# Decays of q applied to the attention result as VectorE takes it out of PSUM, with loads moved

### What does this kernel compute?

```python
gamma = 1.0 - 2.0 ** (-5.0 - np.arange(H))
for t in range(S):
    state = gamma * state + outer(k[:, :, t], v[:, :, t])
    y[:, :, t] = q[:, :, t] @ state / sqrt(64)
x = y with heads side by side                       # (2, 768, 512)
theta = x @ w_theta
u = x + w_tok_r @ (x * cos(theta)) + w_tok_i @ (x * sin(theta))
x = u + relu(u @ w_ch)
h = gelu_tanh(x @ w_in)                             # two halves, u and v
out = x + (u * (w_sg @ layer_norm(v) + b_sg)) @ w_out
```

### What was edited?

q is no longer multiplied by its decays. PE reads it as it was loaded, from three input slots instead of two, and the slot comes free when the outputs of its chunk are done. The result is multiplied by `ydec` as DVE takes it out of PSUM into `x`. ACT then rounds `x` out of SBUF into `xh`, where it read PSUM before, and its second copy is gone. On POOL `scale_q` is gone, and the low parts of the first two token weights are formed in iterations 11 and 12 instead of 3 and 4. In the DVE's queue the low part of x now comes behind the `imaginary` of an earlier chunk. The load of q's decays no longer stands first in ACT's DMA queue, the first two token weights are loaded behind the chunk of index 3 instead of 2, and the bias is loaded behind the mixes. The first theta waits for its weight rows one at a time.

```diff
...
@@ -34,7 +34,7 @@
     ROUND = float(3 << 22)
     EPS = 1e-6
 
-    IN_SLOTS, STAGE, RING, AHEAD = 2, 4, 5, 3
+    IN_SLOTS, Q_SLOTS, STAGE, RING, AHEAD = 2, 3, 4, 5, 3
     WARM, WARM_COLS = 5, 256
     SPARE = 5
 
@@ -117,15 +117,14 @@
 
         EARLY = 2
         a1 = Region(at_ring + EARLY * 2 * S * 4, at_stage)
-        q_in = a1.take("q_in", [P, IN_SLOTS, PAIRS * P])
+        q_in = a1.take("q_in", [P, Q_SLOTS, PAIRS * P])
         kT_in = a1.take("kT_in", [P, IN_SLOTS, PAIRS * P])
         k_in = a1.take("k_in", [P, IN_SLOTS, D])
         v_in = a1.take("v_in", [P, IN_SLOTS, D])
         a2 = Region(at_tok + PRE * 2 * S * 4, at_small)
-        qs = a2.take("qs", [P, 2, PAIRS, P])
         am = a2.take("am", [P, 2, 2, PAIRS, P])
+        ks = a2.take("ks", [P, 2, D])
         YDEAD = (a2.offset - at_tok) // (2 * S * 4)
-        ks = a2.take("ks", [P, 2, D])
         st = a2.take("st", [P, 2, PAIRS, HD])
         xh = a2.take("xh", [P, 2, D], F32R)
         xl = a2.take("xl", [P, 2, D], F32R)
...
@@ -440,12 +438,14 @@
 
         @block.sync
         def _(sp):
-            def load_scores(i):
+            def load_q(i):
+                if i >= Q_SLOTS:
+                    sp.wait_ge(y_done, i - Q_SLOTS + 1)
+                sp.dma_start(q_in[:, i % Q_SLOTS, :], qT[i // CHUNKS, i % CHUNKS]).then_inc(q_arrived[i % Q_SLOTS], 16)
+
+            def load_kT(i):
                 b, c, slot = i // CHUNKS, i % CHUNKS, i % IN_SLOTS
                 before = i - IN_SLOTS + 1
-                if before > 0:
-                    sp.wait_ge(q_ready, before)
-                sp.dma_start(q_in[:, slot, :], qT[b, c]).then_inc(q_arrived[slot], 16)
                 if before > 0:
                     sp.wait_ge(scores_done, before)
                 sp.dma_start(kT_in[:, slot, :], kT[b, c]).then_inc(kT_arrived[slot], 16)
@@ -470,24 +470,32 @@
                     sp.dma_start(buffer(buf)[:, col:col + cols], src).then_inc(arrived, 16)
                     col += cols
 
-            load_scores(0)
+            load_q(0)
+            load_kT(0)
             sp.dma_start(v_in[:, 0, :], v[0, 0]).then_inc(v_arrived[0], 16)
-            load_scores(1)
+            load_q(1)
+            load_kT(1)
             load_values(1)
-            for n in range(DT):
+            for n in range(2):
                 load_weight(n)
-            for i in range(IN_SLOTS, NCH):
-                load_scores(i)
+            load_q(2)
+            for n in range(2, DT):
+                load_weight(n)
+            load_kT(2)
+            load_values(2)
+            for i in range(3, NCH):
+                load_q(i)
+                load_kT(i)
                 load_values(i)
-                if i == IN_SLOTS:
+                if i == 3:
                     for n in range(DT, DT + PRE):
                         load_weight(n)
-                    sp.dma_start(bias[:, :], b_sg).then_inc(late_in, 16)
             for n in range(DT + PRE, len(loads)):
                 load_weight(n)
                 if n == stage_index["weight", first["in_v"]]:
                     sp.wait_ge(bank_full, phases[MIXES - 1].full0 + DT)
                     sp.dma_start(grow[:, :], g_row).then_inc(grow_in, 16)
+                    sp.dma_start(bias[:, :], b_sg).then_inc(late_in, 16)
             for p in phases:
                 if p.name == "out":
                     for n in range(p.n_banks):
...
@@ -511,7 +522,7 @@
                         for r in range(2):
                             rs = slice(r * HD, (r + 1) * HD)
                             mm = pe.matmul(banks[r][:, p * P:(p + 1) * P], kT_in[rs, slot, p * P:(p + 1) * P],
-                                           qs[rs, i % 2, p, :], start=True, stop=True)
+                                           queries(i, rs, p), start=True, stop=True)
                         continue
                     for half in range(2):
                         for r in range(2):
...
@@ -542,7 +553,6 @@
 
                 if i >= 1:
                     pe.wait_ge(x_stored, i)
-                    pe.wait_ge(xh_ready, i)
                 if i % CHUNKS == 0:
                     return
                 pe.wait_ge(state_ready, i - i // CHUNKS)
...
@@ -578,11 +588,11 @@
             def theta(i):
                 pe.wait_ge(xh_ready, i + 1)
                 pe.wait_ge(xl_ready, i + 1)
-                if i == 0:
-                    pe.wait_ge(wtheta_ready, DT)
                 if i >= 2:
                     pe.wait_ge(frac_ready, i - 1)
                 for m in range(DT):
+                    if i == 0:
+                        pe.wait_ge(wtheta_ready, m + 1)
                     hi, lo = xh[:, i % 2, m * P:(m + 1) * P], xl[:, i % 2, m * P:(m + 1) * P]
                     for n, (a, w) in enumerate(((hi, wtheta_hi), (hi, wtheta_lo), (lo, wtheta_hi))):
                         mm = pe.matmul(bank_theta[i % 2][:, :], a, w[:, m, :], start=(m == 0 and n == 0),
...
@@ -707,23 +716,21 @@
 
         @block.scalar
         def _(act):
-            act.dma_start(qdec[:, :, :], q_decay).then_inc(qdec_in, 16)
             act.dma_start(table[:, :], tables).then_inc(tables_in, 16)
             act.dma_start(k_in[:, 0, :], k[0, 0]).then_inc(k_arrived[0], 16)
+            act.dma_start(ydec[:, :, :, :], y_decay).then_inc(ydec_in, 16)
             act.dma_start(ident[:, :], identity).then_inc(ident_in, 16)
 
             def round_wtheta(n):
                 act.wait_ge(stage_in[n], 16)
                 act.activation(wtheta_hi[:, n, :], stage[:, n, 0:D], ACT.Copy).then_inc(wtheta_hi_ready, 1)
 
-            def store_x(i):
-                y = ypair[:, :, 0:2 * P].rearrange("p r (j t) -> p r j t", j=2)
-                act.wait_ge(y_done, i + 1)
+            def round_x(i):
+                act.wait_ge(x_stored, i + 1)
                 if i >= 2:
                     act.wait_ge(theta_done, i - 1)
-                act.activation(xh[:, i % 2, :].rearrange("p (j r t) -> p r j t", r=2, j=2), y, ACT.Copy).then_inc(xh_ready, 1)
-                act.activation(x[:, :, i * P:(i + 1) * P].rearrange("p (j r) t -> p r j t", r=2), y,
-                               ACT.Copy).then_inc(x_stored, 1)
+                act.activation(xh[:, i % 2, :].rearrange("p (m t) -> p m t", m=DT), x[:, :, i * P:(i + 1) * P],
+                               ACT.Copy).then_inc(xh_ready, 1)
 
             def store_xn(i):
                 act.wait_ge(xn_done, i + 1)
@@ -819,7 +826,7 @@
 
             for i in range(NCH + 2):
                 if 1 <= i <= NCH:
-                    store_x(i - 1)
+                    round_x(i - 1)
                 if i < 2:
                     round_wtheta(2 * i)
                     round_wtheta(2 * i + 1)
@@ -831,8 +838,8 @@
                     cosine(i - 3)
                 if i >= 2:
                     to_whole(i - 2)
-                if 3 <= i < 3 + PRE:
-                    split_weight(i - 3)
+                if 4 <= i < 4 + PRE:
+                    split_weight(i - 4)
                 if i == NCH - 2:
                     for r in range(EARLY):
                         split(r)
@@ -923,6 +930,14 @@
                 hi, lo = (t[:, i % 2, :].rearrange("p (m t) -> p m t", m=DT) for t in (xh, xl))
                 dve.tensor_tensor(lo, xT, hi, ALU.subtract).then_inc(xl_ready, 1)
 
+            def store_x(i):
+                if i == 0:
+                    dve.wait_ge(ydec_in, 16)
+                dve.wait_ge(y_done, i + 1)
+                y = ypair[:, :, 0:2 * P].rearrange("p r (j t) -> p r j t", j=2)
+                dve.tensor_tensor(x[:, :, i * P:(i + 1) * P].rearrange("p (j r) t -> p r j t", r=2), y, ydec[:, :, :, :],
+                                  ALU.mult).then_inc(x_stored, 1)
+
             def mask(i, r):
                 if i == 0 and r == 0:
                     dve.wait_ge(cmask_ready, 2)
@@ -1026,12 +1041,13 @@
             masks(0)
             state(0)
             masks(1)
+            store_x(0)
             split_wtheta(0)
+            split_x(0)
             split_wtheta(1)
-            split_x(0)
-            state(1)
             split_wtheta(2)
             split_wtheta(3)
+            state(1)
             masks(2)
             for i in range(2, NCH + 2):
                 if 2 < i <= NCH and i % CHUNKS > 0:
@@ -1040,9 +1056,11 @@
                     fraction(i - 3)
                     magnitude(i - 3)
                 if i <= NCH:
-                    split_x(i - 1)
+                    store_x(i - 1)
                 if i >= 3:
                     imaginary(i - 3)
+                if i <= NCH:
+                    split_x(i - 1)
                 if i + 1 < NCH:
                     masks(i + 1)
                 if i == NCH - 1:
@@ -1129,17 +1147,6 @@
             pool.memset(minus_half[:, :], -0.5).then_inc(half_ready, 1)
             pool.memset(half_pi[:, :], float(np.pi / 2)).then_inc(half_ready, 1)
 
-            def scale_q(i):
-
-                slot = i % IN_SLOTS
```

(37 more changed lines are left out.)

### What did one profiled run look like?

One profiled execution on the slowest core, in us unless ns is written; L12 is line 12 of the kernel. 1 busy time (PEld: TensorE's weight loads), 2 busy tenths in 40 slices (PEclk: granted clock), 3 DMA queues, 4 the chain that ended last, 5 costly groups with the idle time before them and its releaser, 6 DMA issues.

```text
span 359.7 us, 6557 instructions
## 1 busy us (share of the span) xinstructions
PE 350.7 (98%) x2594; PEld 328.5 (91%) x2594; DVE 255.6 (71%) x335; ACT 160.8 (45%) x269; POOL 171.3 (48%) x123
## 2 busy tenths in 40 slices
PE   7789999999999999999999999999999999999996
PEld 5677888788999999999999998998899999999996
DVE  3858999994769886999846450791587499993614
ACT  1547675688623203445252423565319846223000
POOL 4556975724897890286051634298970038000000
PEclk9999999999999999999999999999999999999999
DMA  7965464630293300040061205033520000000404
GB/s 276 389 238 178 122 214 137 202 123 2 89 334 126 112 2 0 2 117 31 0 189 47 87 31 175 0 91 109 150 93 21 2 0 22 2 1 2 157 18 177
DMA packets 19758, 36.58 MB, mean 102 GB/s; under 512 B 2320, under 2 KB 7568, under 8 KB 19728
## 3 DMA queue, kind: packets, MB, share of 16 engines
q1 hardware_dynamic: 19152, 35.53, 30.1%
q10 hardware_dynamic: 576, 0.63, 0.5%
HBM read 33.00 MB, written 3.15 MB: 101 GB/s over the span
## 4 chain that ended last, share of the span: by engine, by line
PE 91%; POOL 3%; issue 3%; DMA 2%; ACTq 0%; DVE 0%; POOLq 0%
PE bank L617 57%; PE ypair L617 19%; PE bank L588 7%; PE ypair L562 3%; PE bank L520 2%; POOL qs L1140 2%; DMA k_in<-in_k 2%; PE bank L575 1%; PE bank L536 1%; POOL ks L1152 1%; PE ypair L552 1%; POOL zr L1159 0%; DVE x L1113 0%; ACTq L711 0%; ACTq L710 0%
## 5 line engine op out<-in xcount | busy, mean ns | idle before, releaser
L617 PE MATMUL bank<-wtok,ring 128*128 128x384 f32 x216 | 39.2, 334 | 0.0
L617 PEld LDWEIGHTS bank<-wtok,ring 128*128 128x128 f32 x216 | 37.6, 188 | 0.1
L617 PE MATMUL bank<-sgop,ring 128*128 128x384 f32 x198 | 35.9, 335 | 0.0
L951 DVE TENSOR_TENSOR ring<-zr,ring 128x512 fp32r<-128x512 f32 x24 | 31.1, 1325 | 6.3 <-ACT ring L766 5.9
L617 PE MATMUL bank<-aop,ring 128*128 128x384 f32 x198 | 35.4, 334 | 0.0
L617 PEld LDWEIGHTS bank<-sgop,ring 128*128 128x128 f32 x198 | 34.4, 188 | 0.5 <-DVE ring L951 0.3
L1171 POOL TENSOR_TENSOR sgop<-stage,sgop 128x768 fp32r<-128x768 f32 (+1 forms) x11 | 22.8, 2101 | 24.6 <-ACT sgop L799 24.6
L617 PEld LDWEIGHTS bank<-aop,ring 128*128 128x128 f32 x198 | 34.4, 188 | 0.0
L951 DVE TENSOR_TENSOR ring<-x,ring 128x768 fp32r<-128x768 f32 x16 | 20.9, 1321 | 18.8 <-ACT ring L766 18.8
L766 ACT ACTIVATE ring<-x 128x768 fp32r<-128x768 f32 x16 | 13.3, 842 | 28.6 <-PE bank L617 28.6
L1140 POOL TENSOR_TENSOR qs<-q_in,qdec 128x512 f32<-128x512 f32 x12 | 16.4, 1365 | 18.6 <-PE ypair L562 8.4
(11 more groups left out here) (150 smaller groups left out, 891.3 us busy)
## 6 DMA issues: line engine op xcount, KB each, us to landing
stage<-in_w_sgT SPq DMA_DIRECT2D x9, 384.0 KB, 3.1
q_in<-in_qT SPq DMA_DIRECT2D x12, 256.0 KB, 3.7
kT_in<-in_kT SPq DMA_DIRECT2D x12, 256.0 KB, 4.2
v_in<-in_v SPq DMA_DIRECT2D x12, 256.0 KB, 2.8
outT<-x SPq DMA_DIRECT2D x16, 192.0 KB, 1.9
k_in<-in_k SPq DMA_DIRECT2D x11, 256.0 KB, 4.3
stage<-in_w_tok_rT SPq DMA_DIRECT2D x6, 384.0 KB, 5.2
stage<-in_w_sgT SPq DMA_DIRECT2D x12, 192.0 KB, 2.5
```

The source lines that it names most:

```text
L617: mm = pe.matmul(banks[p.bank0 + n][:, 0:cols], still[a], move[w], start=(k == 0 and j == 0 and (p.name not in ("tok", "sg") or p.fresh)), ...
L951: dve.tensor_tensor(ring[:, r % RING, 1, 0:n], src, ring[:, r % RING, 0, 0:n], ALU.subtract).then_inc(split_lo, 1)
```

### How fast was the old version?

| | us |
|---|---|
| median of three runs | 361.26 |
| the profiled execution | 361.39 |
| its span in the profile | 359.7 |
| PE busy | 350.7 (98%) |
| DVE busy | 255.6 (71%) |
| POOL busy | 171.3 (48%) |
| ACT busy | 160.8 (45%) |

### What was expected?

PE was taken to bound the kernel, so that each microsecond it saves in the first 40 us reaches the end. 361.3 - 3.0 (waits gone) + 0.5 (tail) = 358.8 us, range 357.3 to 361.0 us.

### Faster or slower?

Change in run time: +0.66%.

| | before | after |
|---|---|---|
| median, us | 361.22 | 363.48 |
| runs | 4 (360.99 to 361.6) | 4 (363.0 to 364.24) |
| ratio, 95% interval | | 1.0066 (1.005 to 1.0082) |
| span of the profiled execution, us | 359.7 | 361.2 |
| PE busy, us | 350.7 | 350.6 |

The account below looks back on a forecast made before the run.

Parts of the forecast that it names:

- POOL's (GpSimd's) scaled q bounds the first 40 us: First 40 us: PE's waits for scaled q (2.8 and 0.3 us) go, plus 0.4 us, less 0.5: 3.0 us gained.
- The loads did become a wait: First 40 us: taking token weights and bias out from before q's loads should keep loads from becoming the new wait.
- VectorE takes twelve reads of PSUM at about 0.65 us: Steady chunks: DVE gives up about as much waiting for POOL as it adds in work; its chunk is about 6.0 us.
- At the tail the last chunk's low part comes late: Chunk 11: low part of x ready at about 84.0 us, wanted by theta at 83.4; costs about 0.5 us.
- The way to the other side: Steady chunks: DVE's chain takes 6.6 us, not 6.0; PE waits 0.45 us in nine; 362.6 us. Slower: chance 0.14.

### Why was the prediction wrong?

The prediction was 358.8 us, with a range of 357.3 to 361.0 us and a chance of 0.74 for faster. The kernel took 363.48 us, 0.66% more than before. The main cause is the order of VectorE's queue at the last attention chunk. Its copy of the result out of PSUM stood behind the low parts of two ring tiles (operands of the later token mix) and two steps of a sine, TensorE stood still for 3.7 us, and its clock fell to half afterwards. With the order altered for that one chunk, the copy first and the ring tiles last, and nothing else, the kernel took 358.25 us, against 361.17 us for the kernel before beside it. With the ring tiles alone put behind the copy it took 361.01 us, and TensorE still stood still for 1.96 us. That the corrected kernel lies near the predicted 358.8 us is in part luck: it gained 4.1 us ahead of the tail where 3.0 us were forecast, and gave 1.1 us back in the token mix, of which the forecast had nothing.

- *POOL's (GpSimd's) scaled q bounds the first 40 us, and 3.0 us are gained there.* The mechanism was right, the size too small. From 33.69 us on TensorE was 4.2 us ahead, and at the last chunk's outputs still (74.47 against 78.65 us). The loads did become a wait, against the forecast, but only of 1.4 us. With the token weights' and the bias' loads put back in front of q's, on top of the ring tiles moved behind the copy, the lead was 1.8 us and not 4.1. Of this difference 0.5 us arose before these loads were issued, so that their order was worth about 1.8 us. It was in the forecast only as what keeps a new wait away.
- *VectorE takes twelve reads of PSUM at about 0.65 us, and gives up as much waiting for GpSimd.* Right, and more than that. The copy took 0.68 us. The low part of x fell from a mean of 1.32 to 0.69 us and the product with the sine from 1.42 to 0.69 us between 40 and 78 us, and VectorE was busy 29.36 us of these 38, where it had been 36.84. The two had run beside GpSimd's scaling of k and its product with the cosine (the low part at 45.97 us beside the one, the product at 47.42 us beside the other). With the scaling of q gone and VectorE's order altered, GpSimd is idle for nearly all the time that they run (idle from 46.63 to 49.88 us, say, where they run from 48.74 to 50.04). TensorE was busy 20.00 of 20 us between 40 and 60 us. The Trainium skill's page "SBUF — State Buffer", section "Who interferes with whom", says that a VectorE instruction with two SBUF inputs contends with a GpSimd instruction that reads SBUF, and that one with at most one such input, outside the modes that use two ports, does not. The trace agrees: the masks, which take one input from PSUM, took 1.27 us for two beside GpSimd (43.30 us, before) and 1.29 us without it (60.78 us), and the copy took 0.68 us beside it too (16.22 us).
- *At the tail the last chunk's low part comes late, which costs 0.5 us.* This step failed, and the forecast's direction with it: the stretch from the last chunk's outputs to the token mix became 5.8 us longer. The forecast put all engines on the old time scale, with the low part ready at 84.0 us and wanted at 83.4. But at the end of the attention TensorE came 4.2 us earlier and VectorE did not. It came to its ring tiles 2.0 us earlier (75.15 against 77.17 us) and was done with them 0.4 us earlier, since they took 4.02 us and not 2.37. The outputs were done at 75.5 us, the copy started at 80.15 us, and the low part was ready at 83.35 us, where TensorE, 4.2 us early, could have used it at 79.2 (83.4 less 4.2). The queue order that was harmless while ScalarE did the copies became the bound as soon as VectorE did them.
- *What was left out.* The diff moves GpSimd's low parts of two token weights into just these iterations. The two ring tiles took 4.02 us with the second of these weights beside them. With the weights early again and the rest as changed, they took 2.37 us and TensorE's wait there was 1.8 us, so this meeting is about half of it. It isn't all: the kernel took 362.49 us.
- *The clock was not in the sum.* Behind the idle 3.7 us the granted clock was 0.50 between 84 and 86 us, and the last chunk's twelve matmuls for theta (x times its weight) took 4.29 us up to the token mix, where they had taken 2.85 us, which is 1.4 us. With the ring tiles alone put behind the copy they came behind a wait of 1.96 us, in an execution that kept the full clock, and took 2.82 us, so that it is the clock and not the wait that stretches them. The Trainium skill's page "TensorE: Matmul & The Clock Gate", section "What's actually happening", says that a gate sets TensorE's clock to 1.2 or 2.4 GHz by how busy it has been recently. By that rule an idle stretch can cost more than its length, and the trace agrees, with the 0.50 behind the 3.7 us.
- *The way to the other side was named, but with the wrong place.* It was put into the steady chunks (0.45 us in each of nine, 362.6 us; added to 358.8 us it is 362.9). Nothing was lost in them. That the time came near is luck: it came from one place at the end.

One part of the measured difference is not settled line by line. The profiled execution shows 1.5 us of the median's 2.3 us. Two of the other three had a mean clock of 0.990, against 0.995 in the profiled one, and there is no trace of them.

### What carries over to other kernels?

When an instruction that frees a buffer moves to another engine, read that engine's queue at the first and the last iterations, not only in the steady ones: work that was put there because nobody waited for it is now in front of something that TensorE waits for. A forecast that makes one engine earlier has to move it against all in-order queues beside it, because the work of the others need not come earlier with it: here TensorE came 4.2 us earlier and VectorE's ring tiles were done 0.4 us earlier. And the engine named in a list of waits is only the last link: moving the named copy on ScalarE ahead in its queue changed nothing (363.37 us), while putting VectorE's copy, which stood further back in the chain, at the head of its queue and the ring tiles behind it took 5.2 us off (358.25 us). Last, one trace of a kernel is one execution. The first transposes stand ahead of every edit to the changed kernel but the one of the loads, and yet they began between 14.82 and 16.31 us in the versions without that one. So the start has to be compared before a difference between two traces is put down to an edit.

### What did the runs show of the hardware that was not expected?

Behind an idle stretch of 2.0 us TensorE's clock fell in one execution and not in another. With the ring tiles behind the copy TensorE stood still for 1.96 us and the granted clock stayed at 1.00. With the old order of the loads as well it stood still for the same 1.96 us, and the clock was 0.63 and 0.51 of full speed in the next two windows (84 to 86 and 86 to 88 us). Of ten runs of the first of these kernels five had a mean clock of 1.0 (median 360.47 us) and five 0.995 (median 361.61 us). So the same small wait has two prices. These ten runs spread over 2.7 us, and the four of the version without the wait over 0.9 us. The wait need not be the only thing that lets the clock fall: of the 27 runs of the kernel before beside these experiments three had 0.994 or 0.995 as well.

A 128x512 bitwise instruction of VectorE with a single SBUF operand (`size`) took 0.43 us alone and 1.55 us beside a 1.85 us instruction of GpSimd. It was held back by 1.1 us, as much as the low part of x, which reads two (0.68 us alone, up to 1.78 us beside GpSimd).
